# Moving the second batch's gates behind the experts, two high parts before a copy, and filling TensorE ahead of the MLP

**Trace summary.** One profiled execution on the slowest core, in us unless ns is written; L12 is line 12 of the kernel. 1 busy time (PEld: TensorE's weight loads), 2 busy tenths in 40 slices (PEclk: granted clock), 3 DMA queues, 4 the chain that ended last, 5 costly groups with the idle time before them and its releaser, 6 DMA issues.

```text
span 667.9 us, 10585 instructions
## 1 busy us (share of the span) xinstructions
PE 613.3 (92%) x3094; PEld 492.1 (74%) x3095; DVE 305.7 (46%) x842; ACT 287.2 (43%) x591; POOL 94.2 (14%) x201
## 2 busy tenths in 40 slices
PE   1999978993789999998999959999999999999997
PEld 1877756763578888777887747888878888788886
DVE  3566677675474145638427534333342222422222
ACT  1566656760574255748436533333332222422222
POOL 4011121220222222323222200000000000000000
PEclk9999999995799999999999969999999999999999
DMA  6166555532286117549618372000030000100001
GB/s 249 57 221 213 197 182 204 176 98 91 83 286 229 47 53 277 193 141 329 248 47 281 111 250 82 0 1 0 1 126 0 0 0 0 63 0 0 0 0 63
DMA packets 38114, 76.78 MB, mean 115 GB/s; under 512 B 2936, under 2 KB 15224, under 8 KB 37568
## 3 DMA queue, kind: packets, MB, share of 16 engines
q1 hardware_dynamic: 34992, 66.32, 28.7%
q0 software_dynamic: 2800, 9.18, 4.0%
q10 hardware_dynamic: 288, 0.88, 0.4%
HBM read 65.36 MB, written 11.01 MB: 114 GB/s over the span
## 4 chain that ended last, share of the span: by engine, by line
PE 51%; issue 25%; POOLq 8%; DVE 6%; DMA 5%; POOL 1%; DVEq 1%; ACT 1%; SPq 1%; ACTq 0%
PE bank L964 13%; PE bank L965 13%; PE bank L966 13%; PE bank L773 3%; DMA v_flat<-in_v 3%; PE bank L786 2%; POOLq L526 2%; PE bank L754 2%; PE bank L814 2%; PE bank L813 2%; POOLq L514 2%; DMA tau_f<-in_tau 1%; POOLq L517 1%; DVE p_sb L1154 1%; POOLq L523 1%
## 5 line engine op out<-in xcount | busy, mean ns | idle before, releaser
L1550 DVE TENSOR_TENSOR g_sb<-g_sb,bank 128x512 f32<-128x512 f32 x48 | 33.0, 687 | 139.9 <-ACT g_sb L718 139.9
L718 ACT ACTIVATE g_sb<-bank 128x512 f32<-128x512 f32 x48 | 28.7, 598 | 145.9 <-PE bank L966 145.8
L964 PE MATMUL bank<-yT_hi,hiA 128*128 128x512 f32 x192 | 76.1, 396 | 0.0
L964 PE MATMUL bank<-hiB,gT_hi 128*128 128x512 f32 x192 | 75.3, 392 | 0.5 <-DVE gT_lo L1552 0.2
L965 PE MATMUL bank<-yT_lo,hiA 128*128 128x512 f32 x192 | 75.2, 392 | 0.0
L966 PE MATMUL bank<-yT_hi,loA 128*128 128x512 f32 x192 | 75.2, 392 | 0.0
L966 PE MATMUL bank<-hiB,gT_lo 128*128 128x512 f32 x192 | 74.8, 389 | 0.0
L965 PE MATMUL bank<-loB,gT_hi 128*128 128x512 f32 x192 | 74.7, 389 | 0.0
L1488 DVE TENSOR_TENSOR loB<-raw,hiB 128x512 fp32r<-128x512 f32 x80 | 51.1, 685 | 27.9 <-ACT hiB L648 27.9
L1488 DVE TENSOR_TENSOR loA<-raw,hiA 128x512 fp32r<-128x512 f32 x64 | 40.0, 684 | 22.5 <-ACT hiA L648 22.5
L1154 DVE CUSTOM_DVE_ANT_0 p_sb<-bank,mask 128x288 f32<-128x288 f32 (+1 forms) x96 | 37.5, 427 | 27.5 <-PE bank L773 24.0
(11 more groups left out here) (209 smaller groups left out, 1191.2 us busy)
## 6 DMA issues: line engine op xcount, KB each, us to landing
raw<-in_w SPq DMA_DIRECT2D x32, 1024.0 KB, 5.9
v_flat<-in_v SPq DMA_DIRECT2D x8, 584.0 KB, 8.1
raw<-in_w_in SPq DMA_DIRECT2D x4, 1024.0 KB, 5.5
raw<-in_w_out SPq DMA_DIRECT2D x4, 1024.0 KB, 8.7
vT_sb<-in_vT SPq DMA_DIRECT2D x8, 448.0 KB, 6.7
k_sb<-in_kT SPq DMA_DIRECT2D x7, 480.0 KB, 4.2
x_tokens<-xc SPq DMA_DIRECT2D x24, 128.0 KB, 2.4
y_in<-y_tokens SPq DMA_DIRECT2D x12, 256.0 KB, 4.5
```

Of the source, the lines that this page charges most:

```text
L964: pe.matmul(ps, lhs_hi, rhs_hi, start=first_, stop=False)
L1550: dve.tensor_tensor(g_sb[f % 2][:, :], g_sb[f % 2][:, :], g_ps[f % 2][:, :], ALU.max).then_inc(leaky_done, 1)
```

**Old kernel.**

| what | before |
|---|---|
| time, median of 3 | 665.16 us |
| the profiled execution's own time | 669.64 us |
| its span | 667.9 us |
| TensorE busy | 613.3 us (92%) |
| VectorE busy | 305.7 us (46%) |
| ScalarE busy | 287.2 us (43%) |
| mean granted TensorE clock | 0.972 |

**Reference program.**

```python
def _moe_ref(x, expert_emb, tau, w1, w2):      # x 1536x512, 8 experts, F 1024
    logits = xn @ en.T / tau                   # xn, en: rows over their norms
    expert_idx = np.argmax(logits, axis=1)
    probs = softmax(logits)
    gate_w = probs[np.arange(N), expert_idx]
    for e in range(E):
        mask = expert_idx == e
        h = np.maximum(x[mask] @ w1[e], 0.0)
        out[mask] = gate_w[mask, None] * (h @ w2[e])

def _moe2_ref(x, w_in, w_out):                 # 512 -> 2048 -> 512
    h = x @ w_in
    g = np.maximum(0.01 * h, h)
    return g @ w_out
```

**Change tried.** The diff moves VectorE's `inverse_norms(1)` and `gates(1)` and ScalarE's `gate_exp(1)` from ahead of the loop over the experts to behind it. ScalarE waits there for `ss_done` instead. In an expert's first block, ScalarE writes high parts 6 to 13, and no longer 6 to 11, before it copies the product `y_ps`, and 14 and 15 behind it. TensorE waits for the third and the fourth weight piece each at the row that first reads it. Behind the experts TensorE makes 64 transposes of the identity into a bank that nothing reads, before it waits for the MLP's inputs.

```diff
@@ ScalarE @@
             act.activation(xT_hi[:, :, :], xT_ps[:, :].rearrange("p (c t) -> p c t", c=CD), ACT.Copy).then_inc(xhi_done, 1)
-            gate_exp(1)
+            act.wait_ge(ss_done, 2)
             with act.Fori(0, E, 2) as e0:
...
-                        next_weights(range(6, 12))
+                        next_weights(range(6, 14))
                         act.wait_ge(y_done, k + 1 + AHEAD)
                         act.wait_ge(y_stored, k * 16 + DMA_AHEAD)
                         act.activation(y_sb[:, :], y_ps[:, :], ACT.Copy).then_inc(yev_done, 1)
-                        next_weights(range(12, 16))
+                        next_weights(range(14, 16))
+            gate_exp(1)
             total = act.value_load(itab[0:1, 2 * E:2 * E + 1], min_val=E, max_val=MAXB)
@@ TensorE @@
+            def keep_busy(records, ps):
+                for _ in range(records):
+                    pe.transpose(ps[:, 0:P], ident[:, :], ident[:, :])
...
                         pe.wait_ge(yev_done, k + 1)
-                        for piece in (2, 3):
-                            pe.wait_ge(split_done[piece], e * 4 + AHEAD)
                         for f in range(CF):
+                            if f % 4 == 0:
+                                pe.wait_ge(split_done[2 + f // 4], e * 4 + AHEAD)
...
+            keep_busy(64, bank[6])
             total = pe.value_load(itab[0:1, 2 * E:2 * E + 1], min_val=E, max_val=MAXB)
@@ VectorE @@
             square_sums()
-            inverse_norms(1)
-            gates(1)
             with dve.Fori(0, E, 2) as e0:
...
+            inverse_norms(1)
+            gates(1)
             total = dve.value_load(itab[0:1, 2 * E:2 * E + 1], min_val=E, max_val=MAXB)
```

**Predicted.** The prediction took TensorE to bound the kernel from the experts' first block to the end, with gains in its waits and lower-clock stretches: 3.8 + 1.2 + 2 + 2 = 9 us less, giving 656.2 us, range 652 to 661.

**After the run.** The kernel now needs 1.1% less time.

The changed kernel takes 657.85 us (median of 4 runs, 656.56 to 659.85) against 665.27 us of the kernel before (4 runs, 664.86 to 665.42). The ratio is 0.9892 with a 95% interval of 0.9867 to 0.9918, so about 7.4 us less. The profiled execution took 656.56 us, with a mean granted clock of 0.986.

The account below looks back on a forecast made before the run.

Parts of the forecast that it names:

- the gates: Experts' start: moving the second batch's gates behind the experts removes TensorE's wait and lower clock behind it, 5 us.
- the splits: Experts' blocks: two high parts before ScalarE's copy shorten two waits by about 1 us each, plus some lower clock: 2 us.
- the clock ahead of the MLP: MLP's start: granted clock of 0.58 behind the wait for experts' rows should be higher; 2 us counted of at most 3.4.
- the gates' wait: Experts' start: TensorE's wait for ScalarE's first rectified half, queued behind the second batch's gates, goes almost wholly: 3.8 us.
- about 1.2 us more: Experts' start: gained because the product after the wait for the rectified half need not run at the lower clock.
- The fill: Behind the experts: 64 transposes take about 5.6 us, end before the rows arrive, and cannot shorten that wait.
- The gates in the hole ahead of the MLP: Between experts and MLP: gates stand in the 7.7 us hole where ScalarE and VectorE have nothing else to do.
- The separate wait for the last weight piece: In the experts: TensorE's own wait for the last weight piece gives nothing that the forecast could see.

**Why the prediction was right, and where a term was off.**

The forecast was 656.2 us, 9 us less, as a sum of 5 us for the gates, 2 us for the splits and 2 us for the clock ahead of the MLP. Measured were 657.85 us, 7.4 us less, and 7.5 us less in a second session. Direction and mechanisms were right in the main; one term was too large, and part of the reason given for it was wrong.

**The main cause: the second batch's gates in the queues of ScalarE and VectorE at the start of the experts.** Before, ScalarE rectified the first half of the hidden block behind the gates, and TensorE waited 3.75 us for it. With the gates behind the experts, the first product over the hidden block starts 10.44 us after the first expert product and no longer 14.61 us, 4.2 us earlier. In all five profiles with the gates moved this is 10.44 or 10.45 us, and in all three with the gates in front 14.60 or 14.61 us, whatever else was changed. Of the 4.17 us, 2.99 us are ScalarE's: the transposes of the rectified half start 7.30 us after the first expert product, and 10.29 us before. The other 1.18 us are VectorE's, which writes four low parts of weights ahead of the low part of the hidden block that TensorE awaits. It started them 11.36 us after the first expert product, behind the gates; now that is 6.79 us. VectorE's lines before, and then after:

```profile
176.58 2.50 DVE L1488 TENSOR_TENSOR loB<-raw,hiB 128x512 fp32r<-128x512 f32 x4 [1.74 <-ACT hiB L648]
179.00 0.68 DVE L1497 TENSOR_TENSOR hT_lo<-bank,hT_hi 128x512 fp32r<-128x512 f32 x1
```

```profile
170.61 0.69 DVE L1495 TENSOR_TENSOR loB<-raw,hiB 128x512 fp32r<-128x512 f32 x1 [2.46 <-ACT hiB L648]
171.61 1.90 DVE L1495 TENSOR_TENSOR loB<-raw,hiB 128x512 fp32r<-128x512 f32 x3 [0.31 <-ACT hiB L648]
173.43 0.68 DVE L1504 TENSOR_TENSOR hT_lo<-bank,hT_hi 128x512 fp32r<-128x512 f32 x1
```

In time, moving the gates alone took 662.78 us against 665.84 (ratio 0.9948, 0.9927 to 0.9970). Putting them back in the changed kernel left 4.8 of its 7.5 us. This is the largest part by the trace; the times alone, with intervals of over 1 us, do not rank it ahead of the others.

**The term that was mis-sized: 3.8 us for the gates' wait and "about 1.2 us more" for the clock behind it, 5 us in all.** Measured in time, the gates gave 3.1 us alone (2.0 to 4.9) and 2.7 us beside the rest. The wait is worth 2.99 us and not 3.8, and the 1.18 us that follow are VectorE's queue and not the clock: in the profile of before TensorE stood idle for 0.73 us right ahead of the first hidden product, until VectorE's low part was there, so a higher clock would not have started it sooner. The low clock costs something only behind that product, and its cost differs from one execution to the next. From the first hidden product to the second block, the three kernels with the gates in front took 7.80, 6.73 and 6.13 us in their profiles, against 6.12 or 6.13 us with the gates moved: the clock cost 1.7, 0.6 and 0.0 us. The profile of before was the dearest of the three. The forecast took a lower clock seen in one execution as the rule.

**Why the gates alone gave 3.1 us in time and not the trace's 4.2 us is not fully settled.** The interval, 2.0 to 4.9 us, does not rule 4.2 out. In the one profile of that kernel TensorE still waits 2.05 us for the low part in a later expert, and behind it the clock fell to 0.50. With the high parts late but the rest changed, waits of 1.86 and 1.77 us at the same two places brought no fall, and the experts ended 1.9 us sooner (210.85 against 212.71 us). In the profile of the kernel before, the clock fell to 0.50 behind its wait of 2.04 us as well. How often the fall comes was not measured.

**The splits, forecast at 2 us, were right in size, by other terms.** The forecast was about 1 us from each of two waits, and some lower clock behind them. The wait of 2.04 us in the second block, and one of 1.74 us in a later expert, are 0.49 us each now: two high parts fit into ScalarE's wait for the product, and VectorE's low parts follow sooner. With the two parts behind the copy again, these waits were 1.86 and 1.77 us, and the experts took 210.85 us and not 208.16 us, 2.7 us more: the two waits alone, with no fall of the clock behind either. But the stretch behind the experts was 0.7 us shorter (282.11 against 282.82 us), since the earlier low parts get in GpSimd's way (below). 2.0 us net is left; in time it was 2.4 us (660.69 us, against 7.5 us less than before for the whole).

**The fill, 64 transposes of the identity ahead of the MLP, forecast at 2 us, was right in the trace; the times do not settle it.** Without it the clock stood at 0.50 from 382 to 388 us and the stretch behind the experts took 1.89 us more. The fill alone made the kernel before 2.6 us faster (ratio 0.9960, 0.9943 to 0.9976). Taken out of the changed kernel it cost only 0.8 us in the medians, within their scatter, and nothing by the ratios (0.9885 without it, 0.9892 and 0.9897 with it). Its length was forecast too short: 5.6 us from 0.35 us for four, and 7.15 us in the trace, 0.11 us for each. It still ended 1.58 us ahead of the first transposes for the MLP. It is also no guarantee. In the profile with the gates in front, the fill ran, and the clock fell all the same in the sparse first products of the MLP (0.77 and 0.50 in the two windows from 386 to 390 us), and the stretch behind the experts was 284.16 us, as long as without a fill.

**The gates in the hole ahead of the MLP cost nothing there, as forecast.** In the changed kernel VectorE ends them at 377.59 us, and TensorE's first transposes of the MLP's input start at 380.54 us. With the gates moved alone, the hole is 7.70 us, and 7.74 us before.

**The separate wait for the last weight piece** was forecast to give nothing; no run isolates it. In VectorE's queue the low parts of that piece stand ahead of the low part of the hidden block, which TensorE awaits at the same place, so there is little that it could give. The waits there are 1.74 to 2.05 us in the three profiles without it, and 1.86 and 1.77 us with it and the two high parts late.

By the traces the parts are 4.2 + 2.0 + 1.9 = 8.1 us, and the measured 7.4 to 7.5 us lie close to that; the start of the experts alone varied by 5 us over eight profiles. What is missing from the forecast's 9 us is in the gates' term; that the splits reached their 2 us by other terms than those forecast was partly luck.

**What to carry to other kernels.**

Work whose result is needed only at the end should not stand in the queue of an engine that feeds the critical one, and every such queue counts, not only the one that TensorE is seen to wait for; look for the place where both engines idle anyway, and move it there. Price the wait itself from the rows, and leave the lower clock behind it out of the sum or give it a range, since one profile shows one draw of it. When splits or copies are moved earlier, look at what the engine used to leave alone in that time: here GpSimd's store.

**What the runs showed of the hardware.**

**VectorE held up GpSimd's smallest instructions.** Ahead of each store of a block, GpSimd adds one column of integers. Before, it took 190 to 191 ns in every one of 16 blocks. In the changed kernel, where VectorE's subtractions of weights from SBUF now run at the same time in some blocks, it took up to 517 ns (0.5 us in six of 16 blocks; up to 722 ns in the second profile of that kernel), and the issue of the store up to 1322 ns, 1042 ns at most before. By instruction, before and then after (duration in ns: least, median, most):

```profile
L529 POOL TENSOR_TENSOR carry<-zero_i x16: 190/191/191, 188.6 to 384.6; 128x1 int32<-128x1 int32 x16
L509 POOL DMA_INDIRECT y_tokens<-y_sb,dcopy x16: 1007/1022/1042, 189.6 to 385.6; - x16
```

```profile
L529 POOL TENSOR_TENSOR carry<-zero_i x16: 181/191/517, 181.3 to 372.8; 128x1 int32<-128x1 int32 x16
L509 POOL DMA_INDIRECT y_tokens<-y_sb,dcopy x16: 1006/1094/1322, 182.7 to 374.1; - x16
```

In the last block this lies on the path. From the product's copy to the read of the rows for the MLP it is 4.49 us before (383.87 to 388.36 us) and 5.09 us after (372.09 to 377.18 us), and 4.49 us again with the two high parts late. In all four profiles with the high parts early, the hole between the last expert product and the first transposes for the MLP is 8.43 to 8.59 us; in the four without, it is 7.70 to 7.74 us, and the addition takes 183 to 193 ns in every block. The Trainium skill, "SBUF — State Buffer", section "Who interferes with whom", states that a VectorE instruction with two SBUF inputs contends with a GpSimd instruction that reads SBUF, and calls the port pair that the two share an exclusive lock. The trace agrees: the subtractions have two SBUF inputs and take 0.69 us each, and 517 ns is 191 ns and a part of one.

**The clock has two levels, and the same code can get either.** Windows of 2 us read 0.50 (1.2 GHz) or 1.00 (2.4 GHz), or a value between them where it changed. The Trainium skill, "TensorE: Matmul & The Clock Gate", section "What's actually happening", says that the gate passes either half of the pulses or all, and the trace agrees. What was not expected is the size of the luck: experts that are instruction for instruction those of the kernel before took 218.54 us in one execution and 215.12 us in another. Of the 3.4 us, 1.7 are lost up to the second block, and the rest behind its wait of 2.04 us (1.82 us in the other execution), where the clock fell to 0.50 in the first alone.

**The attention's start varied too.** The first expert product came between 162.97 and 167.99 us in the eight profiles. TensorE's waits for VectorE's copies into `v_flat`, the values, in the first 160 us went along with it: none in the changed kernel (163.82 us), 1.9 us in the profile of before (165.22 us), and 3.3 us with the fill alone (167.99 us).
